# Router normalisation: reductions over partitions as matmuls with ones, one iteration a unit

## The diff under test

The maximum and the eight sums over partitions move from GpSimd to the tensor engine: a matmul with a 128x128 matrix of ones for a sum, a transpose, a reduction on VectorE and a matmul with a row of ones for the maximum. One iteration is made in a unit, in units 0 to 7, in place of two in units 0 to 3. So two experts are accumulated ungated, each in an accumulator of its own, and both are gated and added at unit 8. The identity and the masks of the attention come over DMA from constants in place of being made on GpSimd.

```diff
--- before.py
+++ after.py
@@ -1,3 +1,4 @@
+import numpy as np
 import concourse.bass as bass
 from concourse import mybir
 from contextlib import ExitStack
@@ -9,8 +10,6 @@
     ALU = mybir.AluOpType
     ACT = mybir.ActivationFunctionType
     AX = mybir.AxisListType
-    MAX = bass.bass_isa.ReduceOp.max
-    ADD = bass.bass_isa.ReduceOp.add
 
     B, H, S, D = q.shape
     NT, DM = out.shape
@@ -64,6 +63,7 @@
     UF = 256
     U_E = F // UF
     U_M = E * U_E
+    U_BARE = 2 * U_E
     U_F = F2 // UF
     PHASES = [(0, 0), (0, 1), (1, 0), (0, 2), (1, 1), (1, 2)]
     ACC = [0, 1, 0, 1, 0, 1]
@@ -92,6 +92,14 @@
     XSLOTS = 10
     XKEEP = 7
     YBANKS = 4
+
+    row, col = np.arange(P)[:, None], np.arange(P)[None, :]
+    eye = nc.inline_tensor(np.eye(P, dtype=np.float32), name="eye")
+    seen = [(col <= row) & (col > row - STRIDE), (col <= row + STRIDE) & (col > row),
+            (col <= row) & (col // PER_RES == row // PER_RES)]
+    hidden = nc.inline_tensor(np.stack([np.where(s, 0.0, NEG) for s in seen], axis=1).astype(np.float32), name="hidden")
 
     ctx = ExitStack()
     with ctx:
@@ -119,12 +127,12 @@
         logits = sb("logits", [P, TT, E], f32)
         prob = sb("prob", [P, TT, E], f32)
         top = sb("top", [P, 1], f32)
-        top_all = sb("top_all", [P, 1], f32)
+        top_all = sb("top_all", [1, 1], f32)
+        ones = sb("ones", [P, P], f32)
         top_neg = sb("top_neg", [P, 1], f32)
         row_sum = sb("row_sum", [P, TT], f32)
         row_inv = sb("row_inv", [P, TT], f32)
         col_part = sb("col_part", [P, E], f32)
-        col_all = sb("col_all", [P, E], f32)
         col_inv = sb("col_inv", [P, E], f32)
 
         att = ExitStack()
@@ -138,9 +146,7 @@
             score = [sb(f"score{s}", [P, NH, P], f32, att) for s in range(4)]
             probT = [sb(f"probT{s}", [P, NH, P], f32, att) for s in range(2)]
             ctx_n = [sb(f"ctx_n{s}", [P, NH, D], f32, att) for s in range(2)]
-            mask_l0 = sb("mask_l0", [P, P], f32, att)
-            mask_l = sb("mask_l", [P, P], f32, att)
-            mask_s = sb("mask_s", [P, P], f32, att)
+            masks = sb("masks", [P, 3, P], f32, att)
             neg_max = sb("neg_max", [P, GROUPS, NH], f32, att)
             exp_inv = sb("exp_inv", [P, GROUPS, NH], f32, att)
 
@@ -190,7 +196,8 @@
         qk_in = [[sem(f"{n}_in_{kind}") for n in "qk"] for kind in "ls"]
         v_in = [sem(f"v_in_{n}") for n in "ls"]
         gate_in = sem("gate_in")
-        masks_made = sem("masks_made")
+        ident_in = sem("ident_in")
+        masks_in = sem("masks_in")
         pads_made = sem("pads_made")
         filled = sem("filled")
         fill_out = sem("fill_out")
@@ -209,6 +216,9 @@
         logit_ps = sem("logit_ps")
         logit_out = sem("logit_out")
         top_part = sem("top_part")
+        ones_made = sem("ones_made")
+        top_row = sem("top_row")
+        top_one = sem("top_one")
         top_done = sem("top_done")
         top_ready = sem("top_ready")
         prob_made = sem("prob_made")
@@ -373,8 +383,11 @@
                                      view[t * RES_TILE:t * RES_TILE + n_res, :, b, NH + h, :])\
                             .then_inc(v_in[1], 16)
 
+            sp.dma_start(ident[:, :], eye.ap()).then_inc(ident_in, 16)
             for b in range(B):
                 load_qk(b, 0)
+                if b == 0:
+                    sp.dma_start(masks[:, :, :], hidden.ap()).then_inc(masks_in, 16)
                 load_qk(b, 1)
                 load_v_local(b)
                 load_v_strided(b)
@@ -401,34 +414,11 @@
 
         @block.gpsimd
         def _(pool):
-            steps = [0]
-
-            def then_next(ins):
-                steps[0] += 1
-                ins.then_inc(masks_made, 1)
-                pool.wait_ge(masks_made, steps[0])
-
-            def keep(m, base, pattern, mult, fill):
-                view = m if len(pattern) == 1 else m.rearrange("p (a c) -> p a c", a=pattern[0][1])
-                then_next(pool.affine_select(out=view, in_=view, compare_op=ALU.is_ge, fill=fill, base=base,
-                                             pattern=pattern, channel_multiplier=mult))
-
-            then_next(pool.memset(ident[:, :], 0.0))
-            then_next(pool.affine_select(out=ident[:, :], in_=ident[:, :], compare_op=ALU.not_equal, fill=1.0,
-                                         base=0, pattern=[[-1, P]], channel_multiplier=1))
             for m in (kT[0], kT[1]):
                 pool.memset(m[:, :, :, :], 0.0).then_inc(pads_made, 1)
             for m in (v_l, v_s):
                 pool.memset(m[:, :, :, D:D + 1], 1.0).then_inc(pads_made, 1)
-            for m in (mask_l0, mask_l, mask_s):
-                then_next(pool.memset(m[:, :], 0.0))
-            keep(mask_l0[:, :], 0, [[-1, P]], 1, NEG)
-            keep(mask_l0[:, :], STRIDE - 1, [[1, P]], -1, NEG)
-            keep(mask_l[:, :], STRIDE, [[-1, P]], 1, NEG)
-            keep(mask_l[:, :], -1, [[1, P]], -1, NEG)
-            span = RES_TILE * PER_RES
-            keep(mask_s[:, 0:span], 0, [[-1, span]], 1, NEG)
-            keep(mask_s[:, 0:span], PER_RES - 1, [[PER_RES, RES_TILE], [0, PER_RES]], -1, NEG)
+            pool.memset(ones[:, :], 1.0).then_inc(ones_made, 1)
 
             def shift(b, g):
                 n = b * GROUPS + g
@@ -500,30 +490,17 @@
                 if (b, g) == W0_LO_S:
                     split_s_lo(0)
 
-            def all_rows(n):
-                pool.wait_ge(col_part_s, n + 1)
-                pool.partition_all_reduce(col_all[:, :], col_part[:, :], P, ADD).then_inc(col_all_s, 1)
-
             for u in range(-1, U):
                 v_, n = u + 1, u + 2
                 if n < U:
                     make_s(n)
                 if v_ < U:
                     split_w2_lo(v_)
-                if u == -1:
-                    pool.wait_ge(top_part, 1)
-                    pool.partition_all_reduce(top_all[:, :], top[:, :], P, MAX).then_inc(top_done, 1)
-                if 0 <= u < SINKHORN_STEPS // 2:
-                    all_rows(2 * u)
                 if n < U:
                     split_s_lo(n)
-                if 0 <= u < SINKHORN_STEPS // 2:
-                    all_rows(2 * u + 1)
                 if v_ < U:
                     for t in early_t(v_):
                         make_t(PHASE[v_] + 1, t)
-
-        IDENT, MASKS = 2, 11
 
         def fill_copies(kind, f):
             which, pair, half = f // 4, (f // 2) % 2, f % 2
@@ -627,6 +604,20 @@
                                    gate_raw[:, c, :], start=(c == 0), stop=(c == DC - 1))
                 mm.then_inc(logit_ps, 1)
 
+            def top_to_row():
+                pe.wait_ge(top_part, 1)
+                pe.transpose(bank(AUX)[0:1, 0:P], top[:, :], ident[:, :]).then_inc(top_row, 1)
+
+            def top_to_all():
+                pe.wait_ge(top_one, 1)
+                pe.wait_ge(ones_made, 1)
+                pe.matmul(bank(AUX)[:, 0:1], ones[0:1, :], top_all[:, :], start=True, stop=True).then_inc(top_done, 1)
+
+            def sum_columns(n):
+
+                pe.wait_ge(col_part_s, n + 1)
+                pe.matmul(bank(AUX)[:, 0:E], ones[:, :], col_part[:, :], start=True, stop=True).then_inc(col_all_s, 1)
+
             def product(n, i, dst, first):
 
                 s, w = n % 2, W_SLOT[i]
@@ -706,7 +697,7 @@
                                       ident[:, :])
                 mm.then_inc(y_t, 1)
 
-            pe.wait_ge(masks_made, IDENT)
+            pe.wait_ge(ident_in, 16)
             pe.wait_ge(pads_made, 4)
             for f in range(FILLS):
                 fill(0, 0, f)
@@ -737,8 +728,10 @@
             for tt in LOGIT_LATE:
                 logit(tt, B - 1)
             p2(0)
+            top_to_row()
             p7(0)
             p4(0)
+            top_to_all()
             p3(0)
 
             for u in range(U):
@@ -753,6 +746,8 @@
                     down(u, j)
                     if j < len(js_y):
                         turn_back(p_y, js_y[j])
+                if u < SINKHORN_STEPS:
+                    sum_columns(u)
                 if more:
                     p2(n)
                     p7(n)
@@ -948,10 +943,10 @@
             def mask(b, g):
                 n = b * GROUPS + g
                 r, w = rows_of(g), keys_of(g)
-                m = mask_l0 if g == 0 else mask_l if g < L_TILES else mask_s
+                m = 0 if g == 0 else 1 if g < L_TILES else 2
                 dve.wait_ge(scored, n + 1)
                 wait(dve, prob_t, n - 2)
-                mb = m[0:r, 0:w].rearrange("p (o w) -> p o w", o=1).broadcast_to([r, NH, w])
+                mb = masks[0:r, m, 0:w].rearrange("p (o w) -> p o w", o=1).broadcast_to([r, NH, w])
                 dve.scalar_tensor_tensor(score[g % 4][0:r, :, 0:w], score_ps(g)[0:r, :, 0:w], SCALE, mb,
                                          ALU.mult, ALU.add).then_inc(masked, 1)
 
@@ -1046,22 +1041,24 @@
                 e = (n - FIRST[PHASE[n]]) // U_E
```

(44 more changed lines are left out.)

## The program it belongs to

```python
def _moe_ref(x, w_gate, w1, w2):        # x 2304x512, w1 8x512x1024, w2 8x1024x512
    logits = x @ w_gate
    logits = logits - logits.max()
    P = np.exp(logits)
    for _ in range(8):
        P /= P.sum(1, keepdims=True) + 1e-09
        P /= P.sum(0, keepdims=True) + 1e-09
        P *= N / E
    for e in range(E):
        h = np.maximum(x @ w1[e], 0.0)
        out += P[:, e:e + 1] * (h @ w2[e])
    return out

def _moe2_ref(x, w_in, w_out):          # w_in 512x2048, w_out 2048x512
    h = x @ w_in
    g = np.where(h > 0.0, h, np.exp(np.minimum(h, 0.0)) - 1.0)
    return g @ w_out

def _attn_ref(q, k, v):                 # 4 batches, 8 heads, 576 positions, 64
    scores = scale * np.matmul(q, k.transpose(0, 1, 3, 2))
    # heads 0-3: key at most 31 behind the query; heads 4-7: same position modulo 32, not ahead
    scores = np.where(masks, scores, -1e9)
    attn = softmax(scores)
    return np.matmul(attn, v)
```

## Baseline

| | before |
|---|---|
| median of 3 runs | 2196.9 us (2186.95 to 2197.68) |
| profiled execution, its own time | 2191.47 us |
| its span | 2189.7 us |
| TensorE matmul busy | 2059.0 us (94%) |
| VectorE busy | 1456.0 us (66%) |
| GpSimd busy | 1055.5 us (48%) |
| ScalarE busy | 928.7 us (42%) |
| mean granted TensorE clock | 0.974 of full speed |

### Its profile

One profiled execution on the slowest core, in us unless ns is written; L12 is line 12 of the kernel. 1 busy time (PEld: TensorE's weight loads), 2 busy tenths in 40 slices (PEclk: granted clock), 3 DMA queues, 4 the chain that ended last, 5 costly groups with the idle time before them and its releaser, 6 DMA issues.

```text
span 2189.7 us, 29159 instructions
## 1 busy us (share of the span) xinstructions
PE 2059.0 (94%) x10592; PEld 1847.7 (84%) x10592; DVE 1456.0 (66%) x2471; ACT 928.7 (42%) x1702; POOL 1055.5 (48%) x816
## 2 busy tenths in 40 slices
PE   6897558999999999999999999999999999999999
PEld 5786447999999899999999988799999999888888
DVE  3674435666666667666666678866666666678887
ACT  5882112333333343333333456633333333366675
POOL 3253225454545446454544456556444444446542
PEclk8998868999999999999999999999999999999999
DMA  6431001122212122222222221132222222122211
GB/s 144 91 71 40 30 28 58 58 77 59 77 58 78 58 67 69 68 68 68 68 68 68 68 68 59 58 97 68 68 67 68 68 69 66 58 68 68 87 58 58
DMA packets 159262, 147.39 MB, mean 67 GB/s; under 512 B 64656, under 2 KB 126096, under 8 KB 159120
## 3 DMA queue, kind: packets, MB, share of 16 engines
q1 hardware_dynamic: 159120, 145.53, 22.2%
HBM read 140.79 MB, written 4.72 MB: 66 GB/s over the span
## 4 chain that ended last, share of the span: by engine, by line
PE 76%; issue 8%; DVE 7%; ACT 5%; POOL 2%; SPq 2%; DMA 0%; POOLq 0%; DVEq 0%
PE psum L696 13%; PE psum L697 13%; PE psum L698 13%; PE psum L637 12%; PE psum L640 11%; PE psum L639 11%; DVE acc L1070 1%; DVE x_lo_a L991 1%; DVE c L1013 1%; PE psum L585 1%; PE psum L609 1%; SPq L356 1%; SPq L372 1%; ACT elu L857 1%; PE psum L626 1%
## 5 line engine op out<-in xcount | busy, mean ns | idle before, releaser
L490 POOL TENSOR_TENSOR w_lo<-w_raw,w_hi 128x1024 fp32r<-128x1024 f32 x120 | 294.5, 2454 | 860.4 <-ACT w_hi L821 860.4
L1070 DVE SCALAR_TENSOR_TENSOR acc<-psum,prob,acc 128x512 f32<-128x512 f32 x540 | 405.2, 750 | 301.6 <-PE psum L698 291.4
L696 PE MATMUL psum<-w_hi,h_hi 128*128 128x512 f32 x1440 | 569.6, 396 | 0.6 <-issue 0.6
L697 PE MATMUL psum<-w_lo,h_hi 128*128 128x512 f32 x1440 | 569.0, 395 | 0.0
L698 PE MATMUL psum<-w_hi,h_lo 128*128 128x512 f32 x1440 | 566.6, 393 | 0.0
L637 PE MATMUL psum<-x_hi_a,w_hi 128*128 128x384 f32 x1296 | 448.0, 346 | 84.9 <-DVE c L1029 57.1
L640 PE MATMUL psum<-x_hi_a,w_lo 128*128 128x384 f32 x1296 | 442.2, 341 | 0.0
L639 PE MATMUL psum<-x_lo_a,w_hi 128*128 128x384 f32 x1296 | 441.3, 340 | 0.0
L637 PEld LDWEIGHTS psum<-x_hi_a,w_hi 128*128 128x128 f32 x1296 | 246.7, 190 | 106.5 <-DVE c L1029 60.6
L698 PEld LDWEIGHTS psum<-w_hi,h_lo 128*128 128x128 f32 x1440 | 273.8, 190 | 60.0
L696 PEld LDWEIGHTS psum<-w_hi,h_hi 128*128 128x128 f32 x1440 | 274.6, 191 | 46.8 <-issue 0.9
(11 more groups left out here) (115 smaller groups left out, 2771.7 us busy)
## 6 DMA issues: line engine op xcount, KB each, us to landing
w_raw<-in_moe_w_dram SPq DMA_DIRECT2D x192, 512.0 KB, 3.6
w_raw<-in_moe_w_in_dram SPq DMA_DIRECT2D x24, 512.0 KB, 3.4
w_raw<-in_moe_w_out_dram SPq DMA_DIRECT2D x24, 512.0 KB, 3.7
v_l<-in_v_dram SPq DMA_DIRECT2D x24, 128.0 KB, 3.2
out_dram<-acc SPq DMA_DIRECT2D x2, 1536.0 KB, 5.9
raw_l_q<-in_q_dram SPq DMA_DIRECT2D x16, 144.0 KB, 3.2
raw_l_k<-in_k_dram SPq DMA_DIRECT2D x16, 144.0 KB, 2.9
raw_s_q<-in_q_dram SPq DMA_DIRECT2D x16, 144.0 KB
```

Source lines behind the costliest of these rows:

```text
L490: pool.tensor_tensor(w2_lo[n % 2][:, :, :], w2_raw[:, :, :], w2_hi[n % 2][:, :, :].bitcast(f32), ALU.subtract).then_inc(w2_lo_s, 1)
L696: pe.matmul(dst, h_hi[:, i, kk, js], w2_hi[s][:, i, :], start=(i == 0), stop=False)
L697: pe.matmul(dst, h_hi[:, i, kk, js], w2_lo[s][:, i, :], start=False, stop=False)
L1070: ins = dve.scalar_tensor_tensor(a, y, 1.0 if bare else gate_of(n, j), a, ALU.mult, ALU.add)
```

## On the chip

The kernel now needs 2.7% less time.

| | before | changed |
|---|---|---|
| median, shared runs | 2192.76 us (2186.95 to 2197.68, 4 runs) | 2135.26 us (2130.74 to 2146.04, 4 runs) |
| ratio | | 0.9734, 95% interval 0.9702 to 0.9767 |
| profiled execution, its own time | 2191.47 us | 2146.04 us |
| its span | 2189.7 us | 2144.3 us |
| mean granted TensorE clock | 0.974 | 0.983 |

A forecast was written before the change was run, and what follows sets the result against it. GpSimd, held about 14 us by each reduction, was taken to set the pace; 92 us freed, less about 3 for matmuls, 2 for normalisation, 3 for gating and 1 for loads, net 83 to 85: 2112 us, range 2099 to 2123.

The forecast's parts named there:

- What comes free: First five units: with all nine reductions gone from GpSimd, about 92 us come free, all on the path to the end.
- Vector work of the normalisation: VectorE in eight full units, where idle spells are short: the normalisation's operations there cost 2 us.
- too much vector work: Rival in the PSUM run: 2.4 us of vector work per iteration overfills the unit; time stays within 4 us of 2135.
- the matmul's own round trip: Rival in the PSUM run: the tensor engine waits for the matmul with ones in any case; the time stays.
- The gating of two experts: One unit: six rescales (2.46 us) plus six additions (0.75 us each), about 7 us on VectorE, some 3 us reaching TensorE.
- The small matmuls: Tensor engine's own order: eight float32 matmuls with ones and two for the maximum, about 3 us by estimate.
- The loads of constants: Kernel start: two constant loads queue among the first q and k loads, adding about 1 us to 13.4 us of waits.
- The way to a slower kernel: Eight units: TensorE waits before each sum and stays at the lower clock, 124 us more, near 2229 us; chance of slower 0.015.

The follow-up runs named there:

- second profile of the changed kernel: The changed kernel itself, nothing altered, run and profiled again beside the variants; 2138.01 us in the median, ratio 0.9760 to the kernel before.

## Looking back

### Why the prediction was wrong

The change made the kernel faster for the reason forecast, but by 57.5 us where the sum gave 83 to 85 (2112 us were forecast, with a range to 2123; 2135.26 were measured). The main cause of the gain is that each of the nine reductions over partitions held GpSimd for some 14 us although only 0.43 us of it shows as work. The main cause of the shortfall is that two small vector operations of the normalisation, which took 0.18 and 0.31 us while GpSimd stood idle in those reductions, took 1.92 and 2.13 us beside GpSimd's splits of the weights.

- **What comes free, forecast at 92 us: right.** The first five units took 169.8 us before; with the reductions gone and the row sums in PSUM they took 76.7 us, 93 less. With the reductions replaced by copies in the kernel before, the time fell by 66.8 us with two iterations a unit left in place.
- **Vector work of the normalisation, forecast at 2 us: this step failed.** It took the operations' durations from a profile in which GpSimd was idle beside them. In the changed kernel they run at the moment at which GpSimd splits the weights, and end when its splits end. The chain to the partial column sums grows by 3.6 us a unit, and the tensor engine waits 1.6 us in each of eight units, 13.0 us in all; four of those units also have a stretch at 1.2 GHz after the wait and are 1.5 to 1.6 us longer for it. Moving the row sums and their inverses to PSUM, with every operation, size and place in the order kept, took the operations back to 0.18 and 0.31 us, the wait to nothing, the units to 15.8 us and the kernel to 2118.48 us. Two rivals, too much vector work and the matmul's own round trip, are ruled out by the same run.
- **The gating of two experts, forecast at 3 us: mis-sized.** 7 us of operations were counted. The first two alone took 5.4 us, since they waited for GpSimd, all twelve together 13.2 us, and with three evictions among them 15.0 us on VectorE. The unit was 11.7 us longer than a full one: 8.8 us of waiting by the tensor engine and some 3 us of more busy time, at a mean granted clock of 0.81. With the rescales on ScalarE and one addition in each of six later units the unit fell to 15.6 us in the profile. The lengthening of the operations is 6.2 us; how much of the 11.7 it makes, and how much the bunching, was not separated.
- **The small matmuls, forecast at 3 us with the two for the maximum: too high.** All of the normalisation costs 0.2 us a unit above a full one once nothing waits.
- **The loads of constants, forecast at 1 us:** 13.6 us of waits for the first loads against 13.4; making the constants on GpSimd again gave 2139.01 us against 2138.01, no difference.
- **The way to a slower kernel** (the tensor engine waiting before each sum and falling to the lower clock) was dismissed because the partial sums are made well ahead of the matmul that reads them. That lead is 1.9 us where nothing waits, less than the 3.6 us that the waits for GpSimd add. So the wait and the lower clock did come, at a far smaller price than the one named: 13.0 us of waits and about 6 us of clock, not 124 us of slow units.
- **A remainder.** From unit 10 to the end the changed kernel took 1770.6 us and the kernel before 1766.5. Most of the 4 us lies where phases meet: one unit there has a granted clock of 0.84 where it had 1.00, and another 0.84 in place of 0.92. The kernel before with copies took 1766.5 us too; the variants with the matmuls took 4.1 to 6.0 us more, save the one with the row sums alone in PSUM, 1.3 us more. Which of these units have the lower clock differs even between the two profiles of the changed kernel. What ties it to the change is not settled.

The path had a link that the prediction does not name. It let the tensor engine wait for products that need the split weights. From 170 to 365 us in the kernel before, 62.9 us of its waits were for c, which VectorE makes, and 8.7 for the weights' low half; VectorE itself had stood idle for 56.5 us in its fixed order, waiting for the sums from GpSimd (last row, 200 to 340 us):

```profile
PE psum L637 <- DVE c L1029: 45.6, 6, 12.3
PE psum L637 <- DVE c L1043: 17.3, 4, 5.2
PE psum L637 <- POOL w_lo L485: 8.7, 1, 8.7
...
L1094 DVE TENSOR_SCALAR col_inv<-col_all 128x8 f32<-128x8 f32 x8 | 1.4, 171 | 56.5 <-POOL col_all L505 56.5
```

The 92 us do not depend on it: they were read from the spacing of GpSimd's splits.

The sum agrees: in the second profile of the changed kernel the ten gaps are 32.8 us above ten full units of 15.6, where 8 were forecast. Gaps 2 to 9 have 23.1 of it (forecast: 5, for the vector work and the matmuls), the tenth 11.7 (forecast: 3), and the first is 2.1 us below. With the 4 us of the remainder this is the difference between the 83 us of the sum and the 54.7 us between the two profiles' spans, to 1 us. Without the 21.4 us that PSUM takes away the time would have been inside the range, as 2118.48 us are, with the gating still mis-sized.

### What to carry to other kernels

When work leaves an engine, its neighbours' durations may have been measured in its silence: before taking a small operation at its old duration, look at what will run beside it at its new place, and put VectorE and GpSimd timelines side by side. An operation that ends when another engine's ends is waiting, even if it is booked as busy. Here a small intermediate in PSUM (2138.01 to 2118.48 us) and a per-partition scaling on ScalarE (0.63 us beside a split) did not wait for GpSimd's large operations.

### What the runs showed of the hardware

- A reduction over partitions on GpSimd of 128x8 showed 0.43 us and held the engine for about 14 us (6.56 idle before, 7.33 after); a copy of the same tensor in its place took 0.19 us, with no idle time but the wait for its input.
- Two back-to-back GpSimd operations of 2.4 us do not shut VectorE out for both: a waiting vector operation got through as the first ended (1.64 us), and where a second such operation came 0.3 us later, that one waited for the second split (2.13 us).
- With one idle spell of 1.6 us in each of eight units, TensorE's granted clock fell after the spell in four of them (0.53 in the two us behind one, 0.91 in the mean of the unit); in the same eight units without the spells it stayed at 1.00.
- One execution of the changed kernel had 150 to 160 us at 0.50 of the full clock, another at 1.00; with the lower clock up to unit 1 that came with it (0.68 in the first gap) the work behind it started 9.0 us later, with no change in the order of work.
